# Second inverse transform as three products of high and low parts, with the signals' low parts formed on GpSimd

### What does this kernel compute?

```python
h_filt = (np.maximum(pos_emb @ w1, 0.0) @ w2) * window      # (12480, 128)
u = x * v                                                   # (2, 12480, 128)
L = 2 * S
y = irfft(rfft(u, L, axis=1) * rfft(h_filt, L, axis=0)[None], L, axis=1)[:, :S]
t = (x * y).reshape(B * S, D)
h = t @ w_in                                                # 128 -> 2048
g = np.maximum(h, 0.0) + alpha * np.minimum(h, 0.0)
out = g @ w_out                                             # 2048 -> 128
```

### What was edited?

The inverse's matrix and its input Y are each split in a high and a low part, and one float32 product of 512 columns becomes three float32r products of 512 columns. ScalarE forms Yh with one more copy a step, VectorE Yl with one more subtraction. The signals' low part Al moves from VectorE to GpSimd, and Ah and Al get three buffers, so that they are formed two steps ahead; ScalarE's negation of the sine table becomes a function of its own. The inverse of step k - 3 now stands in the middle of the products of step k. P1 is gone (the product is written in Y and added in place), P2 has one buffer, and the tables d3 of the next stage lie in gaps of A's place. The inverse's matrix comes with the program, as two tables of 128 x 128.

```diff
-            im = sb(c, "im", [128, 128])
+            im = sb(c, "im", [128, 2, 128], F32R)
...
-            Ah = sb(c, "Ah", [128, 2, 2, NSIG], F32R)
-            Al = sb(c, "Al", [128, 2, 2, NSIG], F32R)
+            Ah = sb(c, "Ah", [128, AHEAD, 2, NSIG], F32R)
+            Al = sb(c, "Al", [128, AHEAD, 2, NSIG], F32R)
             H = sb(c, "H", [128, 2, 3, NH])
-            P1 = sb(c, "P1", [128, 2, 2, NU])
-            P2 = sb(c, "P2", [128, 2, 2, NU])
+            P2 = sb(c, "P2", [128, 2, NU])
             Y = sb(c, "Y", [128, 2, 2, NU])
+            Yl = sb(c, "Yl", [128, 2, 2, NU], F32R)
+            Yh = sb(c, "Yh", [128, 2, 2, NU], F32R)
...
         @block.gpsimd
+            def split_low(k):
+                pool.wait_ge(ah_ready, k + 1)
+                if k == 1:
+                    pool.wait_ge(sp_stored[0], SP_STORED)
+                pool.tensor_tensor(like_slot(Al, k), in_slot(k), like_slot(Ah, k).bitcast(F32),
+                                   ALU.subtract).then_inc(al_ready, 1)
+
+            for k in range(K1):
+                split_low(k)
...
         @block.tensor
+            def inverse(k):
+                p = k % 2
+                pe.wait_ge(yl_ready, k + 1)
+                if k >= 2:
+                    pe.wait_ge(b_evac, k - 1)
+                product(b_ps[:, p, :, :], (im[:, 0, :], im[:, 1, :]), (Yh[:, p, :, :], Yl[:, p, :, :]),
+                        True, True).then_inc(b_ready, 1)
...
                 product(x_re, sin, im_, False, True)
+                if k >= 3:
+                    inverse(k - 3)
                 product(x_im, cos, im_, True, False)
...
-            def inverse(k):
-                p = k % 2
-                pe.wait_ge(y_ready, k + 1)
-                if k >= 2:
-                    pe.wait_ge(b_evac, k - 1)
-                pe.matmul(b_ps[:, p, :, :], im[:, :], Y[:, p, :, :], start=True, stop=True).then_inc(b_ready, 1)
-
-            for s in range(K1 + 2):
-                if s < K1:
-                    products(s)
-                if s >= 2:
-                    inverse(s - 2)
+            for k in range(K1):
+                products(k)
+            for k in range(K1 - 3, K1):
+                inverse(k)
...
         @block.scalar
+            def y_high(k):
+                act.wait_ge(y_ready, k + 1)
+                act.activation(Yh[:, k % 2, :, :], Y[:, k % 2, :, :], ACT.Copy).then_inc(yh_ready, 1)
...
-            for s in range(-1, K1 + 3):
+            for s in range(-2, K1 + 3):
                 if weight_piece(s):
                     weights(*weight_piece(s))
-                if s + 1 < K1:
-                    split_high(s + 1)
+                if s + 2 < K1:
+                    split_high(s + 2)
+                if 0 <= s + 1 < K1:
+                    negate(s + 1)
...
                 if s >= 3:
                     evacuate_b(s - 3)
                 if 0 <= s < K1:
                     evacuate_filter(s)
+                if 0 <= s - 1 < K1:
+                    y_high(s - 1)
...
         @block.vector
-            def split_low(k):
-                p = k % 2
-                dve.wait_ge(ah_ready, k + 1)
-                dve.tensor_tensor(like_slot(Al, k), in_slot(k), like_slot(Ah, k).bitcast(F32),
-                                  ALU.subtract).then_inc(al_ready, 1)
-
             def combine(k):
...
-                dve.tensor_tensor(Y[:, p, :, :], P1[:, p, :, :], P2[:, p, :, :], ALU.add).then_inc(y_ready, 1)
+                dve.tensor_tensor(Y[:, p, :, :], Y[:, p, :, :], P2[:, :, :], ALU.add).then_inc(y_ready, 1)
+
+            def y_low(k):
+                p = k % 2
+                dve.wait_ge(yh_ready, k + 1)
+                dve.tensor_tensor(Yl[:, p, :, :], Y[:, p, :, :], Yh[:, p, :, :].bitcast(F32),
+                                  ALU.subtract).then_inc(yl_ready, 1)
...
-            for s in range(-1, K1 + 1):
-                if s + 1 < K1:
-                    split_low(s + 1)
+            for s in range(K1 + 1):
+                if s < K1:
+                    multiply(s)
+                    combine(s)
                 if s >= 1:
-                    combine(s - 1)
-                if s < K1 and s >= 0:
-                    multiply(s)
+                    y_low(s - 1)
                 if weight_piece(s):
                     weights(*weight_piece(s))
```

More of the change, by code:

```diff
@@ L70 @@
 D3S = 3
+AHEAD = 3
 LAG = 6
@@ L77, with build @@
 CHUNKS = NT * FC
-def build(nc, dft2, posT, w1, w2, winj, wins, xv, dft1, idft2, dft3, xg, w_in, w_out, alpha, out):
+def build(nc, dft2, idft2, posT, w1, w2, winj, wins, xv, dft1, dft3, xg, w_in, w_out, alpha, out):
     spill = nc.dram_tensor("spill", (NCK, N2, SPILLED, 4 * CW), F32, kind="Internal").ap()
@@ L116, in build @@
             A = sb(c, "A", [128, NCK, KEPT, 4, CW])
-            d1 = sb(c, "d1", [ROWS, NP])
-            im = sb(c, "im", [128, 128])
+            im = sb(c, "im", [128, 2, 128], F32R)
             with ExitStack() as c1:
@@ L121, in build @@
                 ub = sb(c1, "ub", [ROWS, 2, G, N2])
+                d1 = sb(c1, "d1", [ROWS, NP])
+                sb(c1, "room", [128, 448])
                 sp_sb = sb(c1, "sp_sb", [128, 3, SPILLED * 4, CW])
@@ L127, in build @@
             fneg = sb(c, "fneg", [128, 2, 2, 128], F32R)
-            Ah = sb(c, "Ah", [128, 2, 2, NSIG], F32R)
-            Al = sb(c, "Al", [128, 2, 2, NSIG], F32R)
+            Ah = sb(c, "Ah", [128, AHEAD, 2, NSIG], F32R)
+            Al = sb(c, "Al", [128, AHEAD, 2, NSIG], F32R)
             H = sb(c, "H", [128, 2, 3, NH])
-            P1 = sb(c, "P1", [128, 2, 2, NU])
-            P2 = sb(c, "P2", [128, 2, 2, NU])
+            P2 = sb(c, "P2", [128, 2, NU])
             Y = sb(c, "Y", [128, 2, 2, NU])
+            Yl = sb(c, "Yl", [128, 2, 2, NU], F32R)
+            Yh = sb(c, "Yh", [128, 2, 2, NU], F32R)
             Bs = sb(c, "Bs", [128, 2, 2, NU])
-            d3 = sb(c, "d3", [K1, D3S, GN, 2, ROWS])
             al = sb(c, "al", [128, FC])
@@ L156, in build @@
                     8: [("xgb", [128, 2, T], F32)],
+                    9: [("d30", [K1, GN, 2, ROWS], F32)],
+                    10: [("d31", [K1, GN, 2, ROWS], F32)],
+                    11: [("d32", [K1, GN, 2, ROWS], F32)],
                 }.get(p, []):
@@ L164, in build @@
             pq, bb = [[held[f"{n}{i}"] for i in range(RINGS)] for n in ("pq", "bb")]
+            d3 = [held[f"d3{i}"] for i in range(D3S)]
             gf = [held[f"gf{i}"] for i in range(FP)]
@@ L205, in build @@
         y_ready = sem("y_ready")
+        yh_ready = sem("yh_ready")
+        yl_ready = sem("yl_ready")
         b_ready = sem("b_ready")
@@ L296, in like_slot @@
         def like_slot(x, k):
-            return x[:, k % 2, :, :].rearrange("q r (c j) -> q r c j", c=NCK)
+            return x[:, k % AHEAD, :, :].rearrange("q r (c j) -> q r c j", c=NCK)
         def signals(x):
@@ L349, in _ @@
                 if i == NGR - 4:
-                    sp.dma_start(im[:, :], idft2).then_inc(im_loaded, 16)
+                    sp.dma_start(im[:, :, :].bitcast(F32), idft2).then_inc(im_loaded, 16)
                 if i == NGR - 3:
@@ L391, in load_table @@
                     sp.wait_ge(conv_ready, 2 * (g - D3S) + 2)
-                sp.dma_start(d3[:, g % D3S, :, :, :], dft3[g]).then_inc(d3_loaded[g % D3S], 16)
+                sp.dma_start(d3[g % D3S][:, :, :, :], dft3[g]).then_inc(d3_loaded[g % D3S], 16)
             def load_gate(i):
@@ L538, in product @@
                 return pe.matmul(ps, wl, dh, start=False, stop=stop)
+            def inverse(k):
[5 more added lines that the diff above has]
+                        True, True).then_inc(b_ready, 1)
             def products(k):
-                p, f = k % 2, k % TABLES
+                p, f, a3 = k % 2, k % TABLES, k % AHEAD
                 pe.wait_ge(fm_loaded[f], (k // TABLES + 1) * 16)
@@ L547, in products @@
                 neg = [fneg[:, p, h, :] for h in range(2)]
-                re, im_ = [[a[:, p, r, :] for a in (Ah, Al)] for r in range(2)]
+                re, im_ = [[a[:, a3, r, :] for a in (Ah, Al)] for r in range(2)]
                 x_re, x_im = x_ps[:, p, 0, 0:NSIG], x_ps[:, p, 1, 0:NSIG]
@@ L580, in conv @@
                     y, w = y_ps[:, OFF[n]:OFF[n + 1]], WIDTHS[n]
-                    pe.matmul(y, re, d3[:, g % D3S, n, 0, 0:w], start=True, stop=False)
-                    mm = pe.matmul(y, im_, d3[:, g % D3S, n, 1, 0:w], start=False, stop=True)
+                    pe.matmul(y, re, d3[g % D3S][:, n, 0, 0:w], start=True, stop=False)
+                    mm = pe.matmul(y, im_, d3[g % D3S][:, n, 1, 0:w], start=False, stop=True)
                 mm.then_inc(conv_ready, 1)
@@ L659, in split_high, with negate @@
                         act.wait_ge(a_back[n], LOT * 2 * 16)
+                if k >= AHEAD:
+                    act.wait_ge(x_ready, k - AHEAD + 1)
+                act.activation(like_slot(Ah, k), in_slot(k), ACT.Copy).then_inc(ah_ready, 1)
+            def negate(k):
```

(31 more changed lines are left out.)

### What does the profiler show before the change?

The page is one execution under the profiler, slowest core; times in us unless marked ns, Lnnn a source line. Parts: engine busy times, 40 slices in busy tenths (PEclk is TensorE's granted clock), DMA queues, the critical chain, the costliest instruction groups (busy, mean ns, idle before and its releaser), DMA issues.

```text
span 1669.4 us, 26951 instructions
## 1 busy us (share of the span) xinstructions
PE 1640.6 (98%) x9518; PEld 1580.7 (95%) x9518; DVE 1338.3 (80%) x2108; ACT 1191.5 (71%) x2265; POOL 483.5 (29%) x262
## 2 busy tenths in 40 slices
PE   8999999999699999999999999999999999999998
PEld 7899888888599999999999999999999999999998
DVE  5756999999587888878887888878888788878886
ACT  2344667777377777777777777777777777777776
POOL 0000000000043444433334444334444333444433
PEclk9999999999799999999999999999999999999999
DMA  8979689996502111121111211111111211111100
GB/s 209 296 244 292 185 237 305 292 264 177 162 19 61 54 45 45 45 64 45 45 45 51 64 45 45 45 56 52 45 45 45 65 50 45 45 50 58 45 20 15
DMA packets 158914, 167.66 MB, mean 100 GB/s; under 512 B 10432, under 2 KB 136924, under 8 KB 158780
## 3 DMA queue, kind: packets, MB, share of 16 engines
q1 hardware_dynamic: 158268, 165.75, 34.2%
q10 hardware_dynamic: 512, 0.18, 0.0%
HBM read 115.10 MB, written 50.79 MB: 99 GB/s over the span
## 4 chain that ended last, share of the span: by engine, by line
PE 96%; DMA 1%; issue 1%; DVE 1%; ACT 1%; POOL 0%; POOLq 0%; ACTq 0%; SPq 0%
PE f_ps L591 11%; PE f_ps L593 11%; PE o_ps L605 11%; PE o_ps L603 11%; PE f_ps L592 11%; PE o_ps L604 11%; PE a_ps L511 7%; PE b_ps L561 4%; PE x_ps L536 4%; PE x_ps L537 4%; PE x_ps L538 4%; PE y_ps L582 3%; PE y_ps L581 3%; PE a_ps L495 1%; PE r_ps L485 1%
## 5 line engine op out<-in xcount | busy, mean ns | idle before, releaser
L861 DVE SCALAR_TENSOR_TENSOR gf<-ng,oma,f_ps 128x390 f32<-128x390 f32 x1024 | 611.5, 619 | 160.9 <-ACT ng L708 153.1
L475 POOL TENSOR_TENSOR gl<-gf,gh 128x780 fp32r<-128x780 f32 x256 | 482.9, 1886 | 874.7 <-ACT gh L712 874.7
L708 ACT ACTIVATE ng<-f_ps 128x390 f32<-128x390 f32 x1024 | 501.7, 490 | 205.9 <-PE f_ps L593 191.0
L712 ACT ACTIVATE gh<-gf 128x780 fp32r<-128x780 f32 x512 | 438.7, 857 | 70.5 <-DVE gf L861 66.0
L591 PE MATMUL f_ps<-zh,wa 128*128 128x390 f32 x1024 | 355.4, 347 | 1.9 <-DVE zl L851 1.9
L603 PE MATMUL o_ps<-gh,wa 128*128 128x390 f32 x1024 | 349.3, 341 | 2.1 <-POOL gl L475 2.1
L593 PE MATMUL f_ps<-zh,wa 128*128 128x390 f32 x1024 | 348.9, 341 | 0.0
L605 PE MATMUL o_ps<-gh,wa 128*128 128x390 f32 x1024 | 348.3, 340 | 0.0
L592 PE MATMUL f_ps<-zl,wa 128*128 128x390 f32 x1024 | 347.2, 339 | 0.0
L604 PE MATMUL o_ps<-gl,wa 128*128 128x390 f32 x1024 | 347.0, 339 | 0.0
L866 DVE TENSOR_TENSOR gl<-gf,gh 128x780 fp32r<-128x780 f32 x256 | 248.9, 972 | 67.0 <-ACT gh L712 59.1
(11 more groups left out here) (58 smaller groups left out, 1827.1 us busy)
## 6 DMA issues: line engine op xcount, KB each, us to landing
xvb<-in_xv SPq DMA_DIRECT2D x64, 392.0 KB
fm<-dft SPq DMA_DIRECT2D x91, 256.0 KB, 3.4
bd<-Bs SPq DMA_DIRECT2D x91, 256.0 KB, 3.6
pq<-bd SPq DMA_DIRECT2D x124, 182.0 KB
spill<-sp_sb SPq DMA_DIRECT2D x72, 192.0 KB, 4.1
A<-spill SPq DMA_DIRECT2D x36, 384.0 KB, 5.4
xgb<-in_xg SPq DMA_DIRECT2D x64, 195.0 KB, 3.1
out<-ob SPq DMA_DIRECT2D x64, 195.0 KB, 2.1
```

The source lines that it names most:

```text
L475: pool.tensor_tensor(gl[:, p % GP, :, 0:W], gf[p % FP][:, :, 0:W], gh[:, p % GP, :, 0:W].bitcast(F32), ALU.subtract).then_inc(gl_pool, 1)
L708: act.activation(ng[:, q % NR, 0:W], f_ps[:, q % FR, 0:W], ACT.Relu, scale=-1.0).then_inc(ng_ready, 1)
L712: act.activation(gh[:, p % GP, :, 0:W], gf[p % FP][:, :, 0:W], ACT.Copy).then_inc(gh_ready, 1)
L861: dve.scalar_tensor_tensor(gf[p % FP][:, q % 2, 0:W], ng[:, q % NR, 0:W], oma[:, j:j + 1], f_ps[:, q % FR, 0:W], ALU.mult, ALU.add).then_i ...
```

### How long did it take before?

| | |
|---|---|
| time, median of 3 runs | 1669.95 us (1668.54 to 1670.15) |
| the profiled execution: time, span | 1671.17 us, 1669.4 us |
| mean granted TensorE clock | 0.99 of full speed |
| busy over the span | PE 98%, DVE 80%, ACT 71%, POOL 29% |
| chain that ended last, by engine | PE 96%, DMA 1%, issue 1%, DVE 1%, ACT 1% |
| chain, by line of the stage | b_ps L561 4%, x_ps L536, L537, L538 4% each |

### Did it help?

Change in run time: +5.3%.

The changed kernel takes 1760.0 us (median; 1757.8 to 1761.6), the kernel before 1669.6 us: ratio 1.0533, 95% interval 1.0516 to 1.0550, 90 us slower. The profiled span is 1759.5 us against 1669.4 us.

The account below looks back on a forecast made before the run. The prediction took TensorE to bound the second-transform stage, its step falling from 2.94 to 2.76 us, with ScalarE within 0.05 us. About 11 us won, less 2 us for the longer chain, led to 1660 us, range 1653 to 1673.

Parts of the forecast that it names:

- GpSimd takes 1.89 us for a subtraction of this size, well under the step, two steps ahead: Second-transform stage: GpSimd's subtraction for Al takes 1.89 us, fits within the step and runs two steps ahead.
- The strongest way to the other side: ScalarE, with 2.72 us of work, stalls for transfers and Y; step 3.05 us, kernel 1681; slower overall had chance 0.17.
- VectorE's work, about 2.5 us: Second-transform step: VectorE loses a 0.95 us subtraction, gains one of 512 columns at about 0.65, leaving 2.5 us.
- the price of the three products: TensorE's inverse: a product of parts takes 0.23 us, three take 0.69, replacing the plain inverse's 0.87 us.
- the gain that the transfers leave: The 36 reload steps, with transfer engines full from 255 to 285 us, get only a third of the gain.
- the gain of a free step: TensorE's step in the second-transform stage falls by about 0.18 us to 2.76, 16 us over 91 steps.
- near 2.9: Second-transform steps that also split weights (0.3 us) would be near 2.9 us, ScalarE being within 0.05 us of TensorE.
- The forecast's sum: Over the second-transform stage: about 11 us won, less 2 us for the longer chain at its start and end.

### Why was the prediction wrong?

The forecast was 1660 us, 10 us faster; measured were 1760, 90 us slower, outside the range of 1653 to 1673.

- **The main cause: VectorE's addition for Y and GpSimd's subtraction for Al exclude each other.** Both inputs of the addition lie in SBUF; it starts while GpSimd subtracts, and takes 1.82 us instead of 0.69, 1.1 us more, in all but 5 of the 91 steps. With Y moved to PSUM, so that VectorE's instructions have one SBUF input each, and nothing else changed, additions beside GpSimd took 0.70 us and the kernel 1672.7 us: 87 of the 90 us. Yl's output stayed in SBUF there and it took 0.68 us beside GpSimd, so the inputs decide. With Al on VectorE again and GpSimd idle, the addition in place took 0.69 us in every step (the kernel 1793.4 us, by other waits), so it isn't slow by itself. With GpSimd's subtraction cut to half, 1.01 us, the addition took 1.04, and the kernel 1695.5 us. The Trainium skill, "SBUF — State Buffer", section "Who interferes with whom", says that a VectorE instruction with two SBUF inputs contends with a GpSimd instruction that reads SBUF, and that the later one blocks until the earlier has finished. The trace agrees: the addition ends 0.55 us behind GpSimd's end, whether GpSimd takes 1.85 or 1.01 us.
- **The step that failed** was "GpSimd takes 1.89 us for a subtraction of this size, well under the step, two steps ahead". It priced GpSimd as an engine on its own: long, but with time to spare. Being early gave its result slack, but not the addition, which it keeps waiting. The strongest way to the other side was sought in ScalarE and the transfers, at 1681 us; the true one was not among the rivals. The trace of the kernel before doesn't show it: VectorE's subtractions with two SBUF inputs in the network (gl and zl) overlap GpSimd's there by 0.05 us at most.
- **Why it happens in nearly every step.** ScalarE forms Yh as soon as Y is added, then Ah, and the end of Ah starts GpSimd, 1.49 us behind the addition's end, while the next addition is ready 2.06 us behind it (Yl, 0.13 us of waits, two multiplications). So in the steady steps GpSimd is first, and the period is 1.49 + 1.85 + 0.54 = 3.88 us, the measured step. In the 32 steps that split weights a copy of 0.29 us on ScalarE puts GpSimd's start 1.67 us behind the addition's end, and the step is 4.06 us. The new order of ScalarE's work fixes the phase; it is not a cost by itself.
- **VectorE's work, about 2.5 us, was somewhat low:** without GpSimd, in the last steps, its step is 2.75 us, level with TensorE's 2.77 (twelve products of 0.173 and three of 0.23). So each microsecond of blocking went straight into the step.
- **Right: the price of the three products.** Their starts are 0.23 us apart at the full clock (300.14, 300.37, 300.60 with Y in PSUM), 0.69 to 0.70 together, and steps clear of reloads and blocking took 2.79 us against 2.91.
- **Too large: the gain that the transfers leave.** The forecast let the 36 reload steps keep a third of theirs. With the blocking away the kernel gained nothing (1672.7 us, ratio 1.0011): steps ahead of the reloads fell to 2.79 us, but in two of the three reload stretches, with the transfers' share at 0.98, the steps rose to 3.11 and 3.23 against 2.96 and 3.01; in the third, at 1.01, they were 2.97 against 3.06. With the reloads left out of both, the kernel with Y in PSUM is 5.8 us faster than the one before (1662.8 against 1668.5 us). Besides, the gain of a free step was 0.14 us (2.92 to 2.78 in the first 20 steps without reloads), not 0.18; the steps that split weights took 2.89 us, as foreseen (near 2.9). The forecast's sum was also high by its own terms: 36 reload steps at 0.06 us, 23 further steps that split weights at 0.04 and 32 clear ones at 0.18 make 8.8 us, not 11.
- **Why full transfers cost the faster kernel more** is read from the traces and not tested by a run of its own. In the kernel before, a step of 3.84 us was followed by two of 2.67 (from one start of the addition to the next), below TensorE's 2.94: ScalarE and VectorE caught up, and TensorE was busy for 53.32 of 53.32 us of the first reload stretch. With Y in PSUM VectorE's step of 2.75 us is level with TensorE's 2.77, so little can be caught up: a step of 3.82 us was followed by one of 2.75 and one of 2.90. In the same stretch TensorE stood idle for 2.1 us, and after the longest wait (ScalarE's 2.75 us for a store, 1.77 us of idle time on TensorE) it ran at 1.2 GHz (granted clock 0.50 from 243 to 246 us). Of the 5.6 us that these 18 steps took beyond 2.80 each, the three steps around that wait hold 3.7. ScalarE waits less for the stores in all than before (17.3 us against 28.1), but it is busy for 230 of 262 us, against 189.

### What carries over to other kernels?

Before work moves to GpSimd, list VectorE's instructions with two inputs in SBUF. Here such an addition (0.69 us) and GpSimd's subtraction (1.85 us) did not overlap, so their lengths added up, and an engine off the critical path stretched the one on it. Putting one of the two inputs in PSUM, where banks are free, let them run side by side here, the addition at 0.70 us. A kernel whose engines all work for about the length of the step has no time in hand to catch up after a late transfer: here, as the traces read, the shorter step gave its gain back where the transfers were full. A duration that is long only beside another engine's instruction, and ends a fixed time behind that one's end, is likely a wait that the profile counts as work, as here: VectorE's "busy" 338.7 of 351 us held about 100 us of it (88 additions, each 1.86 - 0.70 us too long).

### What did the runs show of the hardware?

- A blocked addition loses nothing beyond the wait: alone it takes 0.69 us, and when held it ends 0.54 to 0.56 us behind GpSimd's end, in 86 additions of the changed kernel and in 86 of the one with half of GpSimd's subtraction.
- The order decides who pays. In the second step of the changed kernel the timeline has the addition first, by 0.05 us: it takes its 0.69, and GpSimd's subtraction is held, 2.32 us instead of 1.85. Yl comes next and waits for that one: 2.31 us instead of 0.68, to 179.94, 0.55 us behind GpSimd's end at 179.39.

```profile
177.02 0.69 DVE L823 TENSOR_TENSOR Y<-Y,P 128x512 f32<-128x512 f32 x1
177.07 2.32 POOL L482 TENSOR_TENSOR Al<-A,Ah 128x768 fp32r<-128x768 f32 x1 [2.03 <-ACT Ah L681]
...
177.63 2.31 DVE L828 TENSOR_TENSOR Yl<-Y,Yh 128x512 fp32r<-128x512 f32 x1
```

- VectorE's instructions with one input in SBUF and one in PSUM are not slowed by GpSimd at all (0.67 to 0.70 us, all of them), nor is GpSimd by them (1.81 to 1.86 us with Y in PSUM).
